# Fused attention and two expert layers: pooled steps with maxima in PSUM, mask copies on ScalarE, and rearranged ends and starts of the layers

### What does this kernel compute?

```python
def _attn_ref(q, k, v):                       # 4 batches, 8 heads, 576 positions, head size 64
    factor = 4
    q_d = q.reshape(B, H, Sd, factor, D).mean(axis=3)      # the same for k_d, v_d
    ...
    def sm_attn(qq, kk, vv):
        s = scale * np.matmul(qq, kk.transpose(0, 1, 3, 2))
        s = s - np.max(s, axis=-1, keepdims=True)
        a = np.exp(s)
        a = a / (np.sum(a, axis=-1, keepdims=True) + 1e-09)
        return np.matmul(a, vv)
    out_up = np.repeat(sm_attn(q_d, k_d, v_d), factor, axis=2)
    mask = np.abs(pos[:, None] - pos[None, :]) < factor
    ...                                       # out_local: the same softmax under the band mask
    return out_up + out_local

def _moe_ref(x, w_gate, w_output_gate, w1, w2):            # x is 2304 x 512, 8 experts, hidden 1024
    logits = x @ w_gate
    e_idx = np.argmax(logits, axis=1)
    gate_w = probs[np.arange(N), e_idx]                    # probs: softmax of logits
    eom = 1.0 / (1.0 + np.exp(-(x @ w_output_gate)))
    for e in range(E):
        mask = e_idx == e
        h = np.maximum(x[mask] @ w1[e], 0.0)
        out[mask] = gate_w[mask, None] * eom[mask, e, None] * (h @ w2[e])
    return out

# _moe2_ref: the same without eom
def reference(**kwargs):
    x = attention output as 2304 x 512
    return _moe2_ref(_moe_ref(x, ...), ...)
```

### Which lines change?

- Pooled steps: the maxima of a pooled unit are reduced into unused columns of the unit's own score bank in PSUM and scaled from there into `dmax`; the sums of the exponentials go beside a column that holds EPS (`dsum_eps`), and a reduction over the two replaces the addition of EPS.
- The three mask copies move from VectorE to ScalarE, and the four edge memsets to VectorE's slot 2; the value sums of batch 0 on GpSimd move from slot 3 to slot 2.
- In the last tile of each layer the copy of the turned hidden tile is made in two halves with a semaphore for each.
- The first layer's last output tile is written to the second half of `hid` in place of `y_sb`, without the waits for the tile before it.
- `transpose_in(1)` stands ahead of the listing of the gates on TensorE, and `x_in_out(1)` ahead of `gates_out` on VectorE.
- In the second layer the list holds five columns in place of six: the token numbers are stored with 128 added, and a sum below 128 marks a place that is not taken.

```diff
         self.v_steps = {k: [] for k in self.slots}
-        for b, slots in ((0, (3, 3, 3)), (1, (6, 6, 7, 7, 8, 8, 9)), (2, (12, 13, 14, 14, 15, 16, 17)),
+        for b, slots in ((0, (2, 2, 2)), (1, (6, 6, 7, 7, 8, 8, 9)), (2, (12, 13, 14, 14, 15, 16, 17)),
...
         dsum = sb_early("dsum", [HALF, RING, 2, 2])
+        dsum_eps = sb_early("dsum_eps", [HALF, RING, 2, 2, 2])
...
         first_rows = [[sem(f"first_rows{j}_layer{layer}") for j in range(1, ROWS)] for layer in range(2)]
+        half_tr = [sem(f"half_tr_layer{layer}") for layer in range(2)]
+        half_hi = [sem(f"half_hi_layer{layer}") for layer in range(2)]
...
-                def store(j):
+                def store(j, last=False):
...
                         pool.sem_inc(pool_step, 1)
-                        g.dma_start(y_rows[bass.ds(j * P, P), :], y_sb[:, :]).then_inc(y_stored, 16)
+                        g.dma_start(y_rows[bass.ds(j * P, P), :], hid[:, DM:] if last else y_sb[:, :]).then_inc(y_stored, 16)
...
                 store(rest + 1)
-                store(rest + 2)
+                store(rest + 2, last=True)
...
             act.dma_start(wg2_cols[:, :, :], w_gate2.rearrange("(k p) e -> p k e", p=P)).then_inc(wg_in, 16)
+
+            act.wait_ge(band_done, 2)
+            a.activation(mask[KS:, 0, 0:KS], mask_hi[KS:, :], ACT.Copy).then_inc(mask_copied, 1)
+            act.wait_ge(mask_copied, 1)
+            a.activation(mask[:, 0, KS:], mask[:, 0, 0:KS], ACT.Copy).then_inc(mask_copied, 1)
+            act.wait_ge(mask_copied, 2)
+            a.activation(mask[:, 1:3, :], mask[:, 0, :].unsqueeze(1).to_broadcast([P, 2, 2 * KS]),
+                         ACT.Copy).then_inc(mask_copied, 1)
...
                                                ACT.Exp, scale=SCALE / FACTOR ** 2, bias=dmax[:, k % RING, c, s:s + 1],
-                                               accum_out=dsum[:, k % RING, c, s:s + 1])
+                                               accum_out=dsum_eps[:, k % RING, c, s, 0:1])
...
-                def y_out(j):
+                def y_out(j, last=False):
...
                     act.wait_ge(y_mm, j + 2)
+                    if last and layer == 0:
+                        a.activation(hid[:, DM:], psum[:, 5, :], ACT.Copy,
+                                     scale=gate_list[:, bass.ds(j, 1)]).then_inc(y_ev, 1)
+                        return
...
                         y_out(j - 1)
-                    act.wait_ge(h_tr, j + 1)
-                    a.activation(hid_hi[:, :, :].rearrange("p (c k) n -> p c (k n)", c=2), psum[:, 2:4, :],
-                                 ACT.Copy).then_inc(hT_hi, 1)
+                    if last:
+                        act.wait_ge(half_tr[layer], 1)
+                        a.activation(hid_hi[:, 0:KF // 2, :].rearrange("p k n -> p (k n)"), psum[:, 2, :],
+                                     ACT.Copy).then_inc(half_hi[layer], 1)
+                        act.wait_ge(h_tr, j + 1)
+                        a.activation(hid_hi[:, KF // 2:, :].rearrange("p k n -> p (k n)"), psum[:, 3, :],
+                                     ACT.Copy).then_inc(hT_hi, 1)
+                    else:
+                        act.wait_ge(h_tr, j + 1)
+                        a.activation(hid_hi[:, :, :].rearrange("p (c k) n -> p c (k n)", c=2), psum[:, 2:4, :],
+                                     ACT.Copy).then_inc(hT_hi, 1)
...
                 tile(rest + 2, last=True)
-                y_out(rest + 2)
+                y_out(rest + 2, last=True)
...
                     w.memset(prob[i][:, :, col:col + 1], EPS).then_inc(consts, 1)
+            w.memset(dsum_eps[:, :, :, :, 1:2], EPS).then_inc(consts, 1)
+
...
                 restart_at_tiles(TOK_TILES)
-                dve.wait_ge(band_done, 2)
+                for s in range(2):
+                    for rows in range(2):
+                        w.memset(select[rows * KS:(rows + 1) * KS, s:s + 1], float(rows == s)).then_inc(selected, 1)
+
+            def mask_edges():
+                dve.wait_ge(mask_copied, 3)
                 lower, higher = slice(0, KS), slice(KS, P)
-                chain.link(w.tensor_copy(mask[higher, 0, 0:KS], mask_hi[higher, :]))
-                chain.link(w.tensor_copy(mask[:, 0, KS:], mask[:, 0, 0:KS]))
-                chain.link(w.tensor_copy(mask[:, 1:3, :], mask[:, 0, :].unsqueeze(1).to_broadcast([P, 2, 2 * KS])))
...
                 ins.then_inc(v_pooled, 1)
-                for s in range(2):
-                    for rows in range(2):
-                        w.memset(select[rows * KS:(rows + 1) * KS, s:s + 1], float(rows == s)).then_inc(selected, 1)
...
                 if order.unit(k, "pooled"):
-                    banks, top = pooled_scores(k), dmax[:, k % RING, :, :]
+                    banks, top = pooled_scores(k), score_banks(k)[0:HALF, 0, 2 * SD:2 * SD + 4].rearrange("p (c s) -> p c s", c=2)
                     chain.link(w.tensor_reduce(top, banks.rearrange("p s c n -> p c s n"), X_AXIS, ALU.max))
-                    w.tensor_scalar(top, top, -SCALE / FACTOR ** 2, None, ALU.mult).then_inc(s_read, 1)
+                    w.tensor_scalar(dmax[:, k % RING, :, :], top, -SCALE / FACTOR ** 2, None, ALU.mult).then_inc(s_read, 1)
...
                     total = dsum[:, k % RING, :, :]
-                    chain.link(w.tensor_scalar(total, total, EPS, None, ALU.add))
+                    chain.link(w.tensor_reduce(total, dsum_eps[:, k % RING, :, :, :], X_AXIS, ALU.add))
...
-            dve.wait_ge(consts, 2 * RING)
+            dve.wait_ge(consts, 2 * RING + 1)
...
                     pool_pair(*order.units[k + 2][1:])
+                if k == 2:
+                    mask_edges()
...
                     dve.wait_ge(gates_listed, layer + 1)
-                    n = 4 if layer == 0 else 6
-                    chain.link(w.tensor_copy(listed[:, 0:n, :], psum[:, 7, 0:n * NCOL].rearrange("p (c n) -> p c n", c=n)))
+                    n = 4 + layer
+                    chain.link(w.tensor_copy(listed[:, layer:layer + n, :], psum[:, 7, 0:n * NCOL].rearrange("p (c n) -> p c n", c=n)))
...
                             chain.link(w.tensor_scalar(e_i[:, :], src_list[:, 0:NCOL], kept, None, ALU.bitwise_and))
-                            chain.link(w.tensor_copy(token_list[:, i, :], e_i[:, :]))
+                            chain.link(w.tensor_scalar(token_list[:, i, :], e_i[:, :], float(P * (1 - i)), None, ALU.add))
...
                         chain.link(w.tensor_tensor(listed[:, 4, :], listed[:, 4, :], listed[:, 5, :], ALU.add))
-                        chain.link(w.tensor_scalar(listed[:, 0, :], listed[:, 0, :], -float(N), float(N), ALU.mult, ALU.add))
-                        w.tensor_tensor(dst_list[:, :], listed[:, 4, :], listed[:, 0, :], ALU.add).then_inc(dst_made, 1)
+                        chain.link(w.tensor_scalar(listed[:, 0, :], listed[:, 4, :], float(P), float(N + P), ALU.is_lt, ALU.mult))
+                        w.scalar_tensor_tensor(out=dst_list[:, :], in0=listed[:, 4, :], scalar=-float(P),
+                                               in1=listed[:, 0, :], op0=ALU.add, op1=ALU.add).then_inc(dst_made, 1)
...
                     split_low(1, E + 1, SLOT)
+                x_in_out(1)
                 gates_out()
-                x_in_out(1)
...
-                def transpose_hidden(j):
+                def transpose_hidden(j, last=False):
...
                                           ident[:, :])
+                        if last and i == KF // 2 - 1:
+                            ins.then_inc(half_tr[layer], 1)
...
-                def down(j, split):
+                def down(j, split, last=False):
...
                     pe.wait_ge(y_ev, j + 1)
-                    pe.wait_ge(hT_hi, j + 1)
+                    if last:
+                        pe.wait_ge(half_hi[layer], 1)
+                    else:
+                        pe.wait_ge(hT_hi, j + 1)
...
                         for i in range(KF):
+                            if last and i == KF // 2:
+                                pe.wait_ge(hT_hi, j + 1)
...
                 up(0, 2 + E * layer)
+                transpose_in(1)
                 pe.wait_ge(gates_ready, layer + 1)
-                n = 4 + 2 * layer
+                first, n = (TAKEN, GATE)[layer], 4 + layer
...
                     ins = m.matmul(psum[:, 7, 0:n * NCOL], row_hot[:, t, :],
-                                   values[:, TAKEN:TAKEN + n, :, t].rearrange("p c n -> p (c n)"),
+                                   values[:, first:first + n, :, t].rearrange("p c n -> p (c n)"),
...
                 split = split_before(1)
-                transpose_in(1)
...
                 down(rest + 1, split_before(rest + 1))
-                transpose_hidden(rest + 2)
-                down(rest + 2, split_before(rest + 2))
+                transpose_hidden(rest + 2, last=True)
+                down(rest + 2, split_before(rest + 2), last=True)
...
                     for i in range(KD):
```

(6 more changed lines are left out.)

### What did one profiled run look like?

The page is one execution under the profiler, slowest core; times in us unless marked ns, Lnnn a source line. Parts: engine busy times, 40 slices in busy tenths (PEclk is TensorE's granted clock), DMA queues, the critical chain, the costliest instruction groups (busy, mean ns, idle before and its releaser), DMA issues.

```text
span 759.2 us, 15799 instructions
## 1 busy us (share of the span) xinstructions
PE 701.4 (92%) x4903; PEld 567.1 (75%) x4904; DVE 490.5 (65%) x960; ACT 342.2 (45%) x564; POOL 195.2 (26%) x263
## 2 busy tenths in 40 slices
PE   4778898799999999999999888999999999999993
PEld 2556666677887788887778676788888888888882
DVE  8889996796689887889888768213436314645110
ACT  4455766543446262646444330124446425555221
POOL 5767874101112112121211001011222221222111
PEclk9987999999999999999999999899999999999997
DMA  9773437787147545447544404314445614651100
GB/s 312 264 252 96 131 86 231 270 314 298 41 154 228 184 133 171 149 155 234 180 152 152 139 15 156 122 44 152 149 152 185 209 41 153 204 203 39 43 28 17
DMA packets 47016, 118.44 MB, mean 156 GB/s; under 512 B 6079, under 2 KB 6079, under 8 KB 46528
## 3 DMA queue, kind: packets, MB, share of 16 engines
q1 hardware_dynamic: 35984, 88.49, 34.9%
q0 software_dynamic: 7200, 22.55, 8.6%
q10 hardware_dynamic: 3792, 6.87, 2.4%
HBM read 100.84 MB, written 18.09 MB: 157 GB/s over the span
## 4 chain that ended last, share of the span: by engine, by line
PE 61%; DVE 19%; issue 9%; ACT 3%; DVEq 2%; POOL 2%; DMA 1%; ACTq 0%; POOLq 0%
PE psum L1243 16%; PE psum L1215 14%; PE psum L1221 8%; PE psum L1248 8%; DVE w_lo L808 4%; PE psum L1230 3%; DVE psum L966 3%; PE psum L1201 2%; PE psum L1144 1%; DVE l_now L966 1%; DMA staged<-in_moe_w 1%; DVE hid_lo L955 1%; PE psum L1064 1%; DVE x_lo L949 1%; PE psum L1178 1%
## 5 line engine op out<-in xcount | busy, mean ns | idle before, releaser
L808 DVE TENSOR_TENSOR w_lo<-staged,w_hi 128x1024 f32 (+1 forms) x128 | 148.1, 1219 | 25.8 <-issue 23.2
L1243 PE MATMUL psum<-w_hi,hid_hi 128*128 128x512 f32 x352 | 141.7, 402 | 4.5 <-ACT hid_hi L651 2.9
L955 DVE TENSOR_TENSOR hid_lo<-psum,hid_hi 128x1024 fp32r<-128x1024 f32 x44 | 53.7, 1220 | 140.6 <-ACT hid_hi L651 140.6
L1215 PE MATMUL psum<-w_hi,x_hi 128*128 128x512 f32 x352 | 142.5, 405 | 1.9 <-ACT x_hi L630 1.6
L1215 PE MATMUL psum<-w_lo,x_hi 128*128 128x512 f32 x352 | 139.9, 398 | 0.0
L1243 PE MATMUL psum<-w_lo,hid_hi 128*128 128x512 f32 x352 | 137.9, 392 | 0.0
L601 ACT ACTIVATE w_hi<-staged 128x1024 f32 (+1 forms) x128 | 125.5, 1049 | 8.2 <-DMA staged<-in_moe_w 5.7
L624 ACT ACTIVATE y_sb<-psum,gate_list 128x512 f32<-128x512 f32 x44 | 30.3, 690 | 201.4 <-PE psum L1248 198.3
L966 DVE CUSTOM_DVE_ANT_0 psum<-y_sb,wg 128x512 f32<-128x512 f32 x168 | 109.8, 724 | 0.0
L1221 PE MATMUL psum<-w_hi,x_lo 128*128 128x512 f32 x352 | 90.0, 398 | 3.4 <-DVE x_lo L949 3.4
L644 ACT ACTIVATE hid<-psum 128x1024 f32<-128x1024 f32 x44 | 45.2, 1028 | 102.0 <-PE psum L1221 101.3
(11 more groups left out here) (189 smaller groups left out, 879.8 us busy)
## 6 DMA issues: line engine op xcount, KB each, us to landing
staged<-in_moe_w SPq DMA_DIRECT2D x128, 512.0 KB, 5.4
y_rows<-y_sb POOLq DMA_DIRECT2D x22, 256.0 KB, 4.7
v_win<-in_v_windows SPq DMA_DIRECT2D x20, 256.0 KB, 2.8
kT<-in_k_cols SPq DMA_DIRECT2D x16, 296.0 KB, 6.7
qT<-in_q_cols SPq DMA_DIRECT2D x16, 288.0 KB, 7.5
x_rows<-x_out ACTq DMA_DIRECT2D x18, 256.0 KB, 3.4
staged<-in_v_alone SPq DMA_DIRECT2D x4, 640.0 KB, 5.5
staged<-in_v_both SPq DMA_DIRECT2D x4, 512.0 KB, 6.7
```

The source lines that it names most:

```text
L808: w.tensor_tensor(w_lo[:, at], staged[:, c * PIECE:(c + 1) * PIECE], w_hi[:, at].bitcast(F32), ALU.subtract).then_inc(lo_done[half], 1)
L955: w.tensor_tensor(lo, psum[:, 2:4, :], hi.bitcast(F32), ALU.subtract).then_inc(hT_lo, 1)
L1215: m.matmul(psum[:, c, :], x_hi[:, i, :], wt[:, o:o + 512], start=(i == 0 and wt is w_hi), stop=False)
L1243: m.matmul(psum[:, 5, :], hid_hi[:, i, :], wt[:, o:o + DM], start=(i == 0 and wt is w_hi), stop=False)
```

### What were the times without the change?

| what | value |
|---|---|
| time, median of 3 runs | 766.05 us (761.61 to 766.32) |
| the profiled execution | 760.9 us, its span 759.2 us |
| mean granted clock of TensorE | 0.972 |
| busy: TensorE, VectorE, ScalarE, GpSimd | 701.4, 490.5, 342.2, 195.2 us |
| chain that ended last, by engine | PE 61%, DVE 19%, issue 9%, ACT 3% |

### What did the forecast say?

VectorE was taken to set the attention's pace, TensorE close behind. Attention 6 to 7 us, its start 1, first layer's end 1, second layer's end 0.4 and start 2 sum to 10 to 11 us off 766.05: 755.5 us, range 748.5 to 761.5.

### What happened to the run time?

New time over old: 0.987, so faster.

| | before | after |
|---|---|---|
| time, median | 764.77 us (761.61 to 766.32, 4 runs) | 753.31 us (752.3 to 754.88, 4 runs) |
| span of the profiled execution | 759.2 us | 751.6 us |

The ratio is 0.987, with a 95% interval of 0.9837 to 0.9903. The medians stand 11.5 us apart, the two profiled spans only 7.6 us: the profiled execution before, 760.9 us, is quicker than each of its four timed runs. Two sets of 19 runs of the kernel before were timed beside the experiments, with medians of 762.79 and 762.90 us; against these the changed kernel is some 9.5 us quicker.

The account below looks back on a forecast made before the run.

Parts of the forecast that it names:

- The held instructions: Attention's pooled steps: scaling of maxima and EPS addition, 528 and 543 ns, should each cost about 0.17 to 0.2 us.
- What of it reaches the attention's end: Attention: of some 11 us leaving VectorE, 6 to 7 us count, with TensorE close behind and the start waiting on loads.
- 1 us more for the start: Attention's start: mask copies moved to ScalarE and value sums one slot forward give perhaps 1 us more.
- The step that failed: Attention to whole kernel: its predicted gain of 6 to 7 us was carried to the end undiminished.
- The seam of the layers: First layer's end: last output about 0.5 us sooner without the logits copy, turn's copy in halves 0.4 us; 1 us together.
- The second layer's start: Second layer: listing 130 columns for 156 saves 1.1 us, input's transposes, 0.85 us, move into TensorE's wait; 2 us.
- The end: End of the second layer: the last turn's copy in two parts gives 0.4 us again.

### Why was the prediction right in its sum and wrong in its shares?

The measured gain, 9.9 us by the ratio of 0.987 (11.5 between the medians), has two causes of about equal size. One is the attention's pooled steps, whose two small VectorE instructions no longer wait for GpSimd: alone this took the kernel from 762.79 to 759.45 us (3.3 us, 2.1 to 4.4), and put back in the changed kernel it cost 4.3 us. The other is the ends and starts of the two expert layers (a last output and a last turn that wait less, a second list of five columns for six, transposes moved ahead of it): alone they took it from 762.90 to 758.86 us (4.3 us, 2.7 to 6.0). The attention's start alone gave 1.3 us between the medians, with an interval that reaches no gain (0.9964 to 1.0004).

**The held instructions.** The prediction said that the two small VectorE instructions of a pooled step, 72x4 elements in 528 and 543 ns on average, were long because of GpSimd, and that they would shrink to 0.17 to 0.2 us. Right: they take 158 and 151 ns. In the trace before, all 17 long ones (0.24 us or more) start while a GpSimd instruction runs and end 0.02 to 0.04 us after the end of one: 1.24 us ended at 86.88 beside 86.85, 0.72 us at 92.55 beside 92.53, 0.75 us at 98.25 beside 98.21. The Trainium skill, page "SBUF — State Buffer", section "SBUF: two separate sides", describes this as a lock of a shared pair of ports; the trace agrees. Nothing was taken out of the program here: but for one more memset the same number of instructions was issued, one reading its operand from PSUM and the other turned into a reduction. That is what makes the run with these steps alone a clean test. With the maxima alone in PSUM the scaling took 157 ns, and the EPS addition, still in SBUF, 469 ns.

**What of it reaches the attention's end.** The prediction took 6 to 7 us of some 11, since TensorE and GpSimd stand close behind, and 1 us more for the start. The two instructions lost 12.2 us; with them alone the attention's end came 5.0 us sooner in the profiles, and in the changed kernel it stands 4.35 us before its end with the pooled steps put back (129.19 and 133.54 us). These differences are good to some 1.8 us, for two kernels with the same attention ended it at 133.54 and 135.36 us. So the term was most likely too large, by 1 to 2 us. In 56 to 104 us VectorE is busy 42.06 us after the change, TensorE 40.94 and GpSimd 39.50, so no one engine stands out any more; that the three set the pace in turn is argued from this and not tested. The bound by the next engine's busy time was the right way to cut the 11 us, and cut them too little.

**The step that failed: a gain in the attention is a gain in the time.** The prediction carried the attention's share of 6 to 7 us to the end undiminished. It was not: with the pooled steps alone the attention ended 5.0 us sooner, the first layer's fifth tile 3.8 us, the span 1.7 us, and the time fell by 3.3 us. A part of that is the profile before, which was a quick one (760.9 us beside a median of 762.79). Another part lies between the attention's end and the fifth tile: 81.37 us before, 82.60 with the pooled steps alone and 82.28 in the changed kernel. With the pooled steps alone two pieces of the chain of waits are longer. One is the fillers (products on TensorE whose result is not used) ahead of the first tile, 6.80 us in place of 6.16, at a granted clock of 0.66 in place of 0.72. The other is a transfer of weights, 10.67 in place of 10.09 us. Before:

```profile
145.93 6.16 PE psum L1144 x40
...
163.25 10.09 DMA staged<-in_moe_w
```

and with the pooled steps alone:

```profile
140.92 6.80 PE psum L1146 x40
...
158.87 10.67 DMA staged<-in_moe_w
```

In the changed kernel the clock also stood lower right after the attention. Its first products there stand in the chain of waits with these lines:

```profile
131.59 0.85 PE psum L1195 x2
132.44 0.48 PE psum L1196 x2
```

and before with these:

```profile
137.65 0.51 PE psum L1168 x2
138.16 0.24 PE psum L1169 x2
```

That is twice the time for the same products, at a granted clock of 0.50 (131.5 to 133.2 us) in place of 1.00 (137.6 to 138.6 us): the lower of the two levels, 1.2 GHz for 2.4. But this does not follow the quicker attention. With the pooled steps alone the same products took 0.51 and 0.24 us; with only the attention's start changed, whose attention ended where it did before, they took 0.84 and 0.48 us, and its stretch to the fifth tile took 82.20 us. So why this stretch is up to 1.2 us longer in some kernels stays open; no run changed it alone.

**The seam of the layers.** Predicted 1.0 us, from the last output that waited for a logits copy and from the turn in halves. Measured 1.1 us: from the first layer's fifth tile to the products of the last logits the traces show 225.64 to 225.69 us in four kernels with the old seam and 224.48 to 224.57 in four with the new. TensorE's wait for the last turned tile fell from 1.43 to 1.07 us, by 0.36 for the 0.4 predicted, and its wait for the last output from 1.55 to 0.87 us, by 0.68 for some 0.5.

**The second layer's start.** Predicted 2 us, from five columns for six in the second list and from transposes moved to where TensorE waits. The work itself got that much shorter: from the start of the second list to the turning of the first tile 7.60 us before and 5.65 after. The moved transposes take 0.44 us ahead of the list, in a wait that took 1.21 us before. But the two profiles give only 0.9 us for the whole start (50.40 to 49.51), because the fillers ahead of the first tile got slower. The stretch of the first list and these fillers, before (us, busy us of PE, PEld, DVE, ACT, POOL, PEclk, DMA share, GB/s):

```profile
454.30:463.30 9.00, 8.97 (x84) 7.99 (x85) 7.25 (x31) 0.00 (x0) 1.98 (x2) 0.81 0.17 45
```

and after:

```profile
448.10:458.60 10.50, 10.50 (x85) 9.51 (x86) 8.75 (x32) 0.00 (x0) 1.97 (x2) 0.67 0.27 73
```

The same products take 1.5 us longer, at a granted clock of 0.67 for 0.81. All three kernels with the new seam and all 17 fillers have 0.67 or 0.68 here, the four with the old seam 0.81 or 0.82. Why is open.

The three other profiles with the old layers have 52.00 to 52.44 us for the start: the profile before is the quick exception, and beside the others the gain is 2.5 to 3.0 us. What differs lies at the very beginning, and goes with a second effect of the seam that the prediction did not have. TensorE used to wait 1.55 and 0.69 us around its last transposes; in three of four such profiles the clock stood lower after that, in none of the four with the new seam, whose waits in the changed kernel are 0.87 and 0.69 us. Eight profiles show this side by side; no run changed that wait alone, and the wait for the last turned tile changed with it, so the link is read from them and not tested. The stretch from the logits' products over the fillers, of a kernel with the old seam (only the attention's start changed; the same columns):

```profile
444.20:451.60 7.40, 7.40 (x41) 7.40 (x41) 3.26 (x9) 2.99 (x4) 0.00 (x0) 0.60 0.03 8
```

of the kernel before in its profile, which was spared:

```profile
443.20:449.00 5.80, 5.80 (x38) 5.80 (x37) 3.28 (x9) 3.05 (x4) 0.00 (x0) 0.71 0.03 13
```

and of the changed kernel:

```profile
437.00:442.80 5.80, 5.80 (x37) 5.80 (x37) 3.29 (x9) 3.03 (x4) 0.00 (x0) 0.71 0.04 15
```

The same fillers and products take 7.40 us at a granted clock of 0.60 and 5.80 at 0.71. With all but the pooled steps they take 5.00 us at 1.00. The Trainium skill, page "TensorE: Matmul & The Clock Gate", section "Part 1: The HAM clock gate (the "warmup" mystery)", says that an idle TensorE falls to 1.2 GHz; the trace agrees as far as the logits' products take 1.85 us in the kernel with only the attention's start changed and 1.06 us in the changed one. With 9 fillers in place of 17 ahead of the second layer's first tile, the tile's transposes came 2.1 us sooner, but the tile behind them took 1.6 us more, and the kernel took 753.26 us in its one run beside 753.31. So leaving out those slow fillers brings nothing back.

**The end.** Predicted 0.4 us, measured 0.5 us: 266.5 us from the second layer's second tile to the end of the span before, 266.0 after.

**Why the sum came out.** Predicted 10 to 11 us, measured 9.9 by the ratio. The pooled steps gave less than their share (3.3 to 4.3 us of time for 6 to 7), and the layers more (4.3 for 3.4), and the attention's start some 1 us, unresolved. A term that was too large and one that came out larger than predicted partly made up for each other, which is luck; the sum is nearer than its terms. Predicted for the time itself were 755.5 us, from a median of three runs, 766.05 us, that lies 3.2 us above those of the 19 runs; measured were 753.31. The single parts add up to 8.7 us between their medians, below the whole; whether the parts help each other is not settled, as their intervals are 1 to 2 us wide to each side. At one place they do: with the earlier value sums and the old scaling, that scaling was held for 1.26 us in the fourth pooled step, and with the scaling from PSUM the same step takes 0.16 us.

### What carries over to other kernels?

Look for tiny VectorE instructions whose mean is several times that of their neighbours of the same shape, and lay them beside GpSimd's timeline: if they end together, move their source to PSUM or use an operation that isn't held, before moving any work. Take the gain as far as the next engine's busy time allows, and don't carry it to the end undiminished: here a gain of 5.0 us in the first stage was 3.3 us in the time. Where TensorE waits at a seam, look also at its clock behind the wait. Take the differences of two profiles only for stretches that several profiles repeat: here the same attention ended up to 1.8 us apart in two profiles, and a stretch of 50 us was 1.6 to 2.0 us quicker in the one profile than in its three likes.

### What did the hardware show that was not expected?

- VectorE's reciprocal of the 72x4 sums (0.174 us on average, 16 of them) was not stretched, though it has its source and destination in SBUF as the held scaling and EPS addition had: the one that started at 40.85 us took 0.17 us inside a GpSimd instruction that ran from 40.75 to 41.79.
- Three of the EPS additions were held over two GpSimd instructions, one begun before them and one after: 1.97, 1.54 and 1.34 us. The scaling was never held past the instruction that ran as it started, though in three cases another began 0.03 to 0.05 us before that one's end.
- A tile that starts 2.1 us sooner with fewer fillers ahead of it ends only 0.5 us sooner: between its transposes and the second list lay 9.1 us for 7.5, at a granted clock of 0.81 from 456.5 to 465.5 us.
- Right after the attention TensorE's granted clock was 0.50 in the changed kernel and in the one with only the attention's start changed, and 1.00 in the kernel before and in the one with the pooled steps alone, so it follows neither the length of the attention nor the pooled steps.
- The second list took 5.67 us at a granted clock of 0.95 and also at 0.74 (with 9 fillers); with six columns in the list it took 6.95 us at 0.69 and also at 0.73 (with only the attention's start changed). Its length went with the columns and not with the clock.
